# Sharing four PSUM banks between up steps and attention steps, and joining attention steps in a fused DeltaNet, feed-forward and mixture-of-experts kernel

**Profile.** How to read it: one execution, slowest core, us unless ns; L and a number is a source line. 1 busy time by engine, 2 the same in 40 slices (tenths; PEclk the granted TensorE clock), 3 DMA queues, 4 the chain that set the end, 5 groups by cost and what they waited for, 6 DMA issues and landing times.

```text
span 880.6 us, 26234 instructions
## 1 busy us (share of the span) xinstructions
PE 816.5 (93%) x10973; PEld 739.2 (84%) x10974; DVE 561.2 (64%) x1645; ACT 336.7 (38%) x591; POOL 97.8 (11%) x103
## 2 busy tenths in 40 slices
PE   3596789999999999999999999999998999999995
PEld 2486668888888888888888988788888999999995
DVE  5959996888778886888488964344685223222342
ACT  4357236444553445344544353333421112111231
POOL 1000000000000100002000200021132211321122
PEclk9657799999999999999999999999999999999998
DMA  8952464139413771277114611337222411111100
GB/s 113 281 159 58 75 138 89 57 88 151 74 30 98 131 101 31 83 138 109 31 48 102 99 47 50 101 37 202 78 56 83 170 36 36 58 49 36 36 19 22
DMA packets 147454, 74.89 MB, mean 85 GB/s; under 512 B 113040, under 2 KB 143760, under 8 KB 146960
## 3 DMA queue, kind: packets, MB, share of 16 engines
q1 hardware_dynamic: 142336, 63.45, 34.3%
q0 software_dynamic: 4160, 9.48, 3.3%
q10 hardware_dynamic: 848, 0.39, 0.2%
HBM read 56.35 MB, written 13.21 MB: 79 GB/s over the span
## 4 chain that ended last, share of the span: by engine, by line
PE 77%; DVE 11%; DMA 3%; ACT 3%; SPq 3%; issue 2%; POOL 0%; POOLq 0%; DVEq 0%; ACTq 0%
PE bank L602 21%; PE bank L584 18%; PE bank L671 12%; PE bank L694 11%; PE bank L484 2%; PE bank L504 2%; PE bank L494 2%; PE bank L515 1%; PE bank L533 1%; ACT gram_d L1169 1%; PE bank L440 1%; DVE inv_tmp L1550 1%; DVE inv_t L1556 1%; DMA kq_in_rows<-in_k 1%; PE bank L458 1%
## 5 line engine op out<-in xcount | busy, mean ns | idle before, releaser
L602 PE MATMUL bank<-wo_hi,g_hi 128*128 128x392 f32 x384 | 137.3, 357 | 8.2 <-DVE g_lo L1647 5.9
L602 PE MATMUL bank<-wo_hi,g_lo 128*128 128x392 f32 x384 | 132.2, 344 | 1.4 <-issue 1.4
L602 PE MATMUL bank<-wo_lo,g_hi 128*128 128x392 f32 x384 | 132.0, 344 | 0.0
L584 PE MATMUL bank<-x_hi,wi_hi 128*128 128x512 f32 x288 | 118.5, 412 | 1.9 <-ACT g_raw L1246 1.4
L584 PE MATMUL bank<-x_lo,wi_hi 128*128 128x512 f32 x288 | 113.7, 395 | 0.0
L584 PE MATMUL bank<-x_hi,wi_lo 128*128 128x512 f32 x288 | 113.6, 394 | 0.0
L1246 ACT ACTIVATE g_raw<-bank 128x512 f32<-128x512 f32 x96 | 57.3, 596 | 144.7 <-PE bank L584 144.5
L1642 DVE SCALAR_TENSOR_TENSOR g_raw<-g_raw 128x512 f32<-128x512 f32 x96 | 66.0, 688 | 72.8 <-ACT g_raw L1246 72.1
L1253 ACT ACTIVATE g_hi<-g_raw 128x512 fp32r<-128x512 f32 x96 | 60.7, 632 | 121.9 <-DVE g_raw L1642 121.9
L1407 ACT ACTIVATE ht_hi<-bank 128x512 fp32r<-128x512 f32 x50 | 29.9, 598 | 166.3 <-PE bank L671 166.3
L671 PE MATMUL bank<-xt_hi,w_hi 128*128 128x256 f32 (+1 forms) x312 | 89.0, 285 | 2.7 <-DVE xt_lo L1857 2.7
(11 more groups left out here) (247 smaller groups left out, 1532.9 us busy)
## 6 DMA issues: line engine op xcount, KB each, us to landing
wo_lo<-wo_lo_d SPq DMA_DIRECT2D x80, 196.0 KB, 2.6
x_rows<-stage SPq DMA_DIRECT2D x24, 192.5 KB
kq_in_rows<-in_k SPq DMA_DIRECT2D x6, 768.0 KB, 7.1
k_raw<-in_k SPq DMA_DIRECT2D x24, 192.0 KB, 6.1
vals<-in_v SPq DMA_DIRECT2D x48, 96.0 KB, 3.1
kq_in_rows<-in_q SPq DMA_DIRECT2D x6, 768.0 KB, 7.5
x_raw<-y_t SPq DMA_DIRECT2D x33, 96.0 KB, 2.4
wo_lo_d<-wo_lo SPq DMA_DIRECT2D x16, 196.0 KB, 1.9
```

Source lines behind the costliest of these rows:

```text
L584: mm = pe.matmul(bank[0][:], a[:, m, P * f:P * f + P], x[:, m, :], start=(m == 0 and x is x_hi and a is wi_hi), stop=(m == KT - 1 and a is ...
L602: mm = pe.matmul(acc[i][:, 0:DX], g[f % 2][:, P * i:P * i + P], w, start=(f == 0 and k == 0), stop=(f == FT - 1 and k == 2))
```

**Starting point.**

- median of 3 runs: 881.01 us (880.08 to 881.94)
- profiled execution: 882.86 us, span 880.6 us
- TensorE (PE) busy: 816.5 us (93%), mean granted clock 0.956
- VectorE (DVE) busy: 561.2 us (64%)
- ScalarE (ACT) busy: 336.7 us (38%)
- GpSimd (POOL) busy: 97.8 us (11%)
- share of the chain that ended last: PE 77%, DVE 11%, DMA 3%, ACT 3%

**Reference program.**

```python
# attention: per head, over 768 steps, head size 48 (k normalised)
y[:, :, t] = einsum('bhd,bhde->bhe', q[:, :, t], state)
v_old = einsum('bhde,bhd->bhe', state, kt)
state = state + bt * einsum('bhd,bhe->bhde', kt, vt - v_old)
# dense layer: 3072 tokens, 384 -> 2048 -> 384
h = x @ w_in
x = maximum(0.01 * h, h) @ w_out
# experts: 8 of 384 -> 1024 -> 384, each token through the one with the largest logit
h = maximum(x[mask] @ w1[e], 0.0)
out[mask] = gate_w[mask, None] * (h @ w2[e])
```

**Change tried.** Four banks (the three of attention and bank 0) are given in turn to up steps and attention steps alike; in the last tile the up steps keep bank 0. The semaphores of the up step become those of the banks. Both halves of the key transposes now stand in slot 2, both halves of the query transposes in slot 13 and of the query-key step in slot 15, all before the down step. The second half of the key gram moves from slot 8 to slot 7, right behind the first state sum, and the second state sum moves to before the down step of slot 12, right behind the second outputs. Copies, masks and additions on ScalarE and VectorE move along: all four masks of a set are in slot 15.

```diff
--- before.py
+++ after.py
@@ -94,13 +94,15 @@
 
 
     def __init__(self):
-        self.n, self.uses, self.of = 0, [0] * 8, {}
+        self.n, self.uses, self.of, self.pool = 0, [0] * 8, {}, (0, 1, 2)
 
     def take(self, step):
         if step in PLACED:
             b = PLACED[step]
+        elif step[:2] == ("H", TT - 1):
+            b = 7
         else:
-            b, self.n = self.n % 3, self.n + 1
+            b, self.n = self.pool[self.n % len(self.pool)], self.n + 1
         before = self.uses[b]
         self.uses[b] += 1
         self.of[step] = (b, before + 1)
@@ -272,7 +274,7 @@
             "kq_in k_in v_in beta_in misc_in wi_in wo_in0 wo_in1 wo_in2 wo_in3 x_in rows_out list_out wt_in0 wt_in1 wt_in2 wt_in3 wt_mm wt_ev wx_mm wxt_rdy wx_done wg_zero inv_zero wx_hi_rdy wx_rdy last_ranks last_taken last_logits "
             "x_part0 x_part1 x_part2 x0_rdy built ident_rdy pads_zero mask_rdy beta_tp beta_cp gram_t root_done norm_chain tm_zero scaled den_rdy inv_ch "
             "tr_ready tt_ready td_ev filled0 filled1 filled2 filled3 filled4 filled5 filled6 filled7 drained0 drained1 drained2 drained3 drained4 drained5 drained6 drained7 diag_a diag_d vals_rdy "
-            "wih wi_split woh wo_split wo_kept0 wo_kept1 wo_kept2 ring0 ring1 ring2 xh x_rdy l1_mm hs_ev gr_ev gh_ev g_rdy l2_mm acc_ev "
+            "wih wi_split woh wo_split wo_kept0 wo_kept1 wo_kept2 ring0 ring1 ring2 xh x_rdy gr_ev gh_ev g_rdy l2_mm acc_ev "
             "iota_rdy no_token_rdy route picked_rdy shift_rdy ex_rdy pos_rdy gate_rdy first_rdy scat xb_zero bi_rdy tab_ch at_rdy tab_rdy "
             "first1_in first2_in raw1_in raw2_in w1h0 w1h1 w1l0 w1l1 w2h0 w2h1 w2l0 w2l1 ids_in0 ids_in1 xb_in0 xb_in1 xt_mm xth xt_rdy m1_mm gather_go scatter_go loads_done hth ht_rdy m2_half m2_mm o_rdy out_s0 out_s1 meta_rdy").split()}
         s = type("Sems", (), s)
@@ -574,16 +576,15 @@
                     pe.wait_ge(s.x_rdy, n + 1)
                 if j == 0:
                     pe.wait_ge(s.wi_split, 2 * KT)
-                    pe.wait_ge(*is_drained(("KK", 1, 1, 1)))
-                else:
-                    pe.wait_ge(s.hs_ev, j)
+                    turns.pool = (0, 1, 2, 7)
+                to, done = fill(("H", n, f))
                 for m in range(KT):
                     if j == 0:
                         pe.wait_ge(s.x0_rdy, m + 1)
                     for a, x in ((wi_hi, x_hi), (wi_hi, x_lo), (wi_lo, x_hi)):
-                        mm = pe.matmul(bank[0][:], a[:, m, P * f:P * f + P], x[:, m, :],
+                        mm = pe.matmul(to[:], a[:, m, P * f:P * f + P], x[:, m, :],
                                        start=(m == 0 and x is x_hi and a is wi_hi), stop=(m == KT - 1 and a is wi_lo))
-                mm.then_inc(s.l1_mm, 1)
+                mm.then_inc(done, 1)
 
             def down(n, f):
                 j = FT * n + f
@@ -723,13 +724,20 @@
                         updates(n + 1, 1)
                     if f in (11, 12):
                         outputs(n + 1, f - 11)
+                    if f == 12:
+                        state_sum(n + 1, 1)
                 if n >= 1 and f == (3 if n == TT - 1 else 8):
                     ranks(n - 1)
                 if nxt:
+                    if f == 2:
+                        for g in range(2):
+                            keys_t(n + 2, g)
                     if f == 13:
-                        queries_t(n + 2, 0)
+                        for g in range(2):
+                            queries_t(n + 2, g)
                     if f == 15:
-                        gram_q(n + 2, 0)
+                        for c in range(2):
+                            gram_q(n + 2, c)
                 if n == TT - 1 and f >= FT - 2:
                     if f == FT - 2:
                         for b in range(3):
@@ -743,21 +751,11 @@
                         old_values(n + 1, 0)
                     if f == 7:
                         state_sum(n + 1, 0)
-                    if f == 12:
-                        state_sum(n + 1, 1)
                 if nxt:
-                    if f == 1:
-                        keys_t(n + 2, 0)
-                    if f == 2:
-                        keys_t(n + 2, 1)
                     if f == 6:
                         gram_k(n + 2, 0)
-                    if f == 8:
+                    if f == 7:
                         gram_k(n + 2, 1)
-                    if f == 13:
-                        queries_t(n + 2, 1)
-                    if f == 15:
-                        gram_q(n + 2, 1)
 
             pe.wait_ge(s.ident_rdy, 1)
             pe.wait_ge(s.pads_zero, 1)
@@ -794,7 +792,7 @@
                 slot(n, f)
 
 
-            pe.wait_ge(s.hs_ev, FT * TT)
+            pe.wait_ge(*is_drained(("H", TT - 1, FT - 1)))
             unit_up(Blk(0, 0), 1, between=lambda: ranks(TT - 1))
             pe.wait_ge(s.last_taken, 1)
             pe.wait_ge(s.acc_ev, SUB * TT)
@@ -1086,12 +1084,12 @@
                     pool.wait_ge(s.list_out, 16)
                 if 3 <= t:
 
-                    pool.wait_ge(s.l1_mm, FT * (t - 1) + 3)
+                    pool.wait_ge(*is_filled(("H", t - 1, 2)))
                     scatter_ids(t - 3)
 
 
             pool.wait_ge(s.x_rdy, TT)
-            pool.wait_ge(s.l1_mm, FT * (TT - 1) + 2)
+            pool.wait_ge(*is_filled(("H", TT - 1, 1)))
             scatter_ids(TT - 3)
             pool.iota(bi_i[:], pattern=[[1, NBK]], base=0, channel_multiplier=0).then_inc(s.bi_rdy, 1)
             pool.iota(ir_i[:], pattern=[[1, RUNS]], base=0, channel_multiplier=0).then_inc(s.bi_rdy, 1)
@@ -1238,12 +1236,12 @@
 
             def split_x(n):
                 act.wait_ge(s.x_in, 160 * n)
-                act.wait_ge(s.l1_mm, n * FT)
+                act.wait_ge(*is_filled(("H", n - 1, FT - 1)))
                 act.activation(x_hi[:], x_raw[:], ACT.Copy).then_inc(s.xh, 1)
 
             def small_h(n, f):
-                act.wait_ge(s.l1_mm, FT * n + f + 1)
-                act.activation(g_raw[f % 2][:], bank[0][:], ACT.Copy).then_inc(s.hs_ev, 1)
+                act.wait_ge(*is_filled(("H", n, f)))
+                act.activation(g_raw[f % 2][:], att_bank(("H", n, f))[:], ACT.Copy).then_inc(drain(("H", n, f)), 1)
 
             def round_g(n, f):
                 j = FT * n + f
@@ -1298,9 +1296,12 @@
                 j, cur, nxt = FT * n + f, is_set(n + 1), is_set(n + 2)
                 if f < FT - 1:
                     small_h(n, f + 1)
+                if nxt and f == 2:
+                    for m in range(4):
+                        copy_t(k_t[n % 2], "KT", n + 2, m)
                 if nxt and f == 13:
-                    copy_t(q_t, "QT", n + 2, 0)
-                    copy_t(q_t, "QT", n + 2, 1)
+                    for m in range(4):
+                        copy_t(q_t, "QT", n + 2, m)
                 if f < FT - 1:
                     round_g(n, f + 1)
                 if n < TT - 1 and f == 14:
@@ -1336,21 +1337,12 @@
                     split_xt(Blk(0, 0))
                     split_xt(Blk(0, 1))
                 if nxt:
-                    if f == 1:
-                        copy_t(k_t[n % 2], "KT", n + 2, 0)
-                        copy_t(k_t[n % 2], "KT", n + 2, 1)
-                    if f == 2:
-                        copy_t(k_t[n % 2], "KT", n + 2, 2)
-                        copy_t(k_t[n % 2], "KT", n + 2, 3)
                     if f == 6:
                         copy_gram(n + 2, 0, 0)
-                    if f == 8:
+                    if f == 7:
                         copy_gram(n + 2, 1, 0)
                     if f == 9:
                         roots(n + 2)
-                    if f == 13:
-                        copy_t(q_t, "QT", n + 2, 2)
-                        copy_t(q_t, "QT", n + 2, 3)
                 if 0 <= j + 2 < FT:
                     split_wo(j + 2)
                 if f == FT - 1:
@@ -1638,7 +1630,7 @@
                 dve.tensor_tensor(x_lo[:], x_raw[:], x_hi[:].bitcast(F32), ALU.subtract).then_inc(s.x_rdy, 1)
 
             def leaky(n, f):
-                dve.wait_ge(s.hs_ev, FT * n + f + 1)
+                dve.wait_ge(*is_drained(("H", n, f)))
                 dve.scalar_tensor_tensor(out=g_raw[f % 2][:], in0=g_raw[f % 2][:], scalar=0.01, in1=g_raw[f % 2][:],
                                          op0=ALU.mult, op1=ALU.max).then_inc(s.gr_ev, 1)
 
@@ -1872,21 +1864,16 @@
                 inv_set, inv = steps_at(n, f)
                 if not is_set(inv_set):
                     inv = range(0)
-                if cur and f == 13:
-                    add_s(n + 1, 1, 0)
-                    add_s(n + 1, 1, 1)
                 if nxt and f == 10:
                     scale_gram(n + 2)
-                if cur and f == 0 and n:
-                    mask_q(n + 1, 1, 0)
-                    mask_q(n + 1, 1, 1)
                 if f < FT - 1:
                     leaky(n, f + 1)
                 if nxt and f == 9:
                     turn_gram(n + 2)
```

(8 more changed lines are left out.)

**After the run.** New time over old: 1.0171, so slower.

The changed kernel takes 895.63 us (median of 4 runs, 890.85 to 897.92) against 881.48 us before (4 runs, 880.08 to 882.38): ratio 1.0171, 95% interval 1.0147 to 1.0195, so it is slower by about 14 to 15 us. The forecast of 882.5 us, range up to 886.5 us, did not hold it.

What follows compares the result with a forecast made beforehand. The prediction took the tensor engine, hardly resting between 180 and 590 us, as the bound. Its terms, -8.3 + 2.4 + 0.6 + 7.2, summed to +1.9 us; it forecast 882.5 us, range 876.5 to 886.5.

Steps and rivals of the forecast that it cites:

- All four masks now stand in front of leaky: Tile boundary: masks put 2.1 us more before leaky(n+1, 0); tensor engine idles 1.8 us, in four tiles 7.2 us.
- The second state sum sheds 0.6 us in each of five tiles: Second state sum, joined: also sheds some of the 0.36 us of issue before it; 5 x 0.6 = 3.0 us saved.
- Each join saves 0.33 us: Keys, queries, query-key step, second key gram: one visit less each in four tiles; 16 x 0.33 = 5.3 us saved.
- the last joined transposes wait 0.3 us for their bank: Last transposes wait for the 0.60 us copy of the up step just ended: eight times some 0.3 us, 2.4 us.
- The old values 0.6 us: Slot 8: old values need the second gram's bank, copied behind the joined step; 0.15 us in four tiles, 0.6 us.
- the 0.09 and 0.11 us that the prediction names for a visit: Half gram alone starts 0.09 us later; first up matmul behind takes 0.34 instead of 0.23 us; visit costs about 0.33 us.
- The strongest way to the other side: Boundary: VectorE slack lets only half the mask delay reach the tensor engine, bank waits vanish; -8.3 + 3.6, about 876.5 us.
- The forecast sum: Whole kernel: savings, bank waits, old values and boundary idle together, -8.3 + 2.4 + 0.6 + 7.2 = +1.9 us.
- slower: Whole kernel: slower by over 0.2%, chance 0.41; within 0.2% had 0.32, faster by over 0.2% had 0.27.

**Why the prediction was wrong.**

**Main cause.** The changed kernel is 14 us slower (895.63 against 881.48 us) because two of its joins starve the tensor engine. The query-key step moved whole in front of the last down step, with all four masks behind it, costs about 10 us: with this alone on shared banks the kernel took 890.2 us against 879.8 us. The second state sum moved right behind the second outputs costs about 5 us: alone it took 885.2 us against 879.8 us. Sharing the banks costs nothing that can be measured (882.3 against 880.4 us, ratio 1.0013, interval from 0.9997).

**Step by step.** A slot is one step of the tile loop (`f` in the diff); a boundary is the passage from one tile to the next. Before the change the second half of the query-key step stood between the first two up steps of the next tile.

- *All four masks now stand in front of leaky; that makes the tensor engine idle 1.8 us at each of four boundaries, 7.2 us: right in size, half right in cause.* The waits were 2.12, 1.80, 1.75 and 2.11 us, 7.8 us in all. But with the second masks put back late the wait was still 0.86 us, because the half query-key step between the first two up steps of a tile had been the work that bridged the 2.7 us which the first slice needs on its way through ScalarE and VectorE. The prediction had counted that move only as a saving. With that half step put back too (and the state sum behind the down step), all four waits went and the ratio to the kernel before fell from 1.0056 to 1.0019.
- *No term for the clock: missed.* Behind two of the four waits the granted clock fell from 2.4 to 1.2 GHz for a while (mean 0.72 over 303 to 309 us) and matmuls of 392 columns started 0.33 us apart instead of 0.18; 1.6 us each, 3.2 us in all. The Trainium skill, page "TensorE: Matmul & The Clock Gate", section "HAM oscillation — how this bites in real kernels", says that a wait between stretches of matmuls can throttle the engine so that what follows starts at the lower clock. With that the trace agrees, though the waits here are shorter than those of the page's example, and the clock fell behind only some of them.
- *The second state sum sheds 0.6 us in each of five tiles, 3.0 us: wrong, the largest error.* Two things failed. The 0.36 us of "issue" (idle time that nothing in the profile ends) read before a state sum belong to the first one, in slot 7, which the change leaves alone; they stand at 0.38 us after. And the join itself loses: by the start times of the down steps, slots 12 to 14 took 3.4 us more over five tiles, where 3.0 us less were forecast, a difference of 6.4 us. Outputs and state sum are 192 small matmul records, each with a weight load, in some 2.9 us, and the engine stops within this stretch for 1.33, 1.89 and 0.62 us where the program has no wait. When the kernel before got 128 additional small matmul records in front of the second outputs, its slot grew by 3.4 to 3.6 us; with the same records in front of the query transposes, by 1.9 us.
- *Each join saves 0.33 us, sixteen of them 5.3 us; the last joined transposes wait 0.3 us for their bank in eight places, 2.4 us; the old values 0.6 us: the net was too hopeful, and small.* The bank waits came as forecast: in each of the seven joined transposes between 180 and 590 us the 17th matmul starts 0.36 us after the 16th, where this step otherwise takes 0.06 us. The wait of the old values showed in two tiles, 0.2 us each. The joined keys then moved the start times by 0.00 to -0.08 us a tile, against -0.03 us forecast. The second key gram gave -0.15 to -0.29 us in three tiles and +0.36 us in the fourth; the 0.09 and 0.11 us that the prediction names for a visit add up to 0.20 us, not 0.33. That join alone gave 886.2 against 885.2 us, no gain.
- *The strongest way to the other side, slack in VectorE in front of the boundary: did not occur.* At the boundary of tiles 1 and 2 VectorE went from the low part of x to the masks and from there through an inverse step to leaky without rest.

The forecast sum was +1.9 us, so its sign was right and "slower" had the largest chance, 0.41; the size was not. By the start times of the down steps in the two profiles the same terms came to +13.3 us: the boundaries +10.4 us (waits 7.8, clock 3.2, the rest -0.6) where 7.2 less 1.3 for the join was forecast; slots 12 to 14 +3.4 us where the state sum was to bring -3.0; keys -0.1 and key gram -0.3 us. The last down step starts 14.5 us later. The 1.2 us between are pieces of both signs that belong to no moved step: +1.4 us in slots 5 and 6 of tile 0, -2.1 us in tile 3, where the kernel before has a stop and a fall of the clock of its own, and in the last tile a load that the tensor engine waits 1.1 us for, against 0.2 us before.

**Why a long stretch stops.** Twelve traces have 43 stops of over 0.5 us without a releaser behind 90 us. Each of them ends 1.3 to 3.7 us after a block of 16 KB began to come in on the instruction queue whose 81 blocks, 1.33 MB, fit the tensor engine's instructions; between 180 and 590 us such blocks come 8 us apart in the mean. (In tile 3 of the changed kernel: block from 472.32 us, stop from 472.8, next matmul at 474.73.) And 42 of the 43 stand in, or at most four matmuls behind, a stretch in which at least 118 small matmul records had already run. They also keep their place in the program: in every kernel with outputs and state sum in one stretch that stops there, it stops behind the 163rd record in tile 0, the 156th in tile 3 and the 146th in tile 4, and every stop in the outputs of tile 1, in stretches of 128 and 192 alike, is behind the 119th. So which tile stops is a matter of where the stretch falls in the stream of instructions, and whether it stops at all goes with its length. All this ties the stops to the supply of instructions; the fetch as their mechanism is inferred from these coincidences, not shown by a run. The Trainium skill, page "Advanced Engine Details and Errata", section "ISA Cache", gives 16 KB, or 256 instructions, as the line of that cache. By that, 192 records with their weight loads are one and a half lines; the trace agrees with the 16 KB, and no run here shows how many lines the cache holds.

**What to carry over.**

An engine that is nearly always busy can still lose time by having its small work gathered in one place: that work was what bridged the waits of the next step and what spread its instructions. Before joining, ask of each piece which chain of other engines it hides, and give a long stretch of tiny matmuls a price for its instructions, not only for its columns. And take an idle time from the very occurrence that the change moves; a row of the same source line in another slot can have another cause.

**What was not expected of the hardware.**

- Small matmuls in a long stretch stop for 0.6 to 1.9 us in mid-stream: 384 instructions (192 matmuls with their weight loads) in some 2.9 us stopped in three of five tiles of the changed kernel and in 10 of 15 over all kernels that have them, 512 in four of four (1.54, 1.52, 1.40 and 1.34 us), 256 in 3 of 40.
- After waits of 1.75 to 2.15 us at a tile boundary the granted clock fell from 2.4 to 1.2 GHz in 5 of 12 cases (changed kernel 2 of 4, with the state sum apart 2 of 4, query-key step alone 1 of 4), after waits of 0.86 us in none of 8. The cost was 1.6 us each time.
- The kernel before has one such stop of its own: 1.45 us inside a down step, in front of its third matmul at 418.2 us and right behind a stretch of 128 small ones. The clock is at its lower level behind it (mean 0.93 over 420 to 430 us).
